# Attention, logit sums, routing and weight splits at other places of a fused attention and two-layer mixture kernel

### Which function is being tuned?

```python
# attention, 4 batches x 8 heads x 576 rows x 64
q_s = softmax(q, over the 64 columns)
k_s = softmax(k, over the 576 rows)
kv  = einsum('bhsd,bhse->bhde', k_s, v)   # 64 x 64 per head
x   = q_s @ kv                            # -> 2304 x 512
# first layer, d_ff 1536
x = (sigmoid(x @ w_gate) * (x @ w_val)) @ w_out
# second layer, 8 experts, d_ff 1024, capacity 576
logits = x @ w_route                               # 2304 x 8
expert = argmax(logits); gate = softmax(logits)[expert]
# token i gets the next free place of its expert's 576
y = relu(places @ w1[e]) @ w2[e]
out[i] = gate[i] * y[expert[i], place[i]]
```

### What was edited?

Seven edits. (1) The attention of pair p begins at place 8p + 2 in place of 8p + 4, and an empty place stands between C and D0, so pre to C come two places earlier and D0, D1 one. (2) The logit sums are done one per place from place 2 to 25 (two per place from 2 to 13 in tile 5), in place of six groups of four; S, R, Z, N, W stand later. (3) From the second tile on, the even column parts of x use the bank `rank_ps` in place of `attn_ps`. (4) The splits of the first expert's weights stand at other places. (5) In the first `hidden`, ACT writes the Relu to a buffer (`h_act`, two slots), then its high part from there; POOL computes the low part from the buffer, and PE waits for the buffer write only. (6) The last tile's 24 logit sums run on DVE without anything between them. (7) `rank_sums` and `counts` of the last tile stand at other points of the first expert's `result`.

In the diff's second half stand, in this order, POOL's loop after its last tile, ACT's `first_hidden`, DVE's logit sums, PE's wait in `hidden`, and PE's `result`.

```diff
-            for at_, kinds_ in enumerate((("pre",), ("A",), ("B",), ("E", "K"), ("Q",), ("C",), ("D0",), ("D1",))):
-                place_ = 8 * p_ + at_ + 4
+            for at_, kinds_ in enumerate((("pre",), ("A",), ("B",), ("E", "K"), ("Q",), ("C",), (), ("D0",), ("D1",))):
+                place_ = 2 + 8 * p_ + at_
-        SUMS = {(0, 2): [("L", 0)], (1, 0): [("L", 1)], (1, 2): [("L", 2)], (2, 0): [("L", 3)], (2, 2): [("L", 4)], (3, 0): [("L", 5)]}
-        ROUTING = {**SUMS, (3, 2): [("S", 0)], (4, 1): [("R", 0)], (5, 0): [("Z", 0)], (5, 2): [("N", 0)],
-                   (6, 0): [("W", 0)], (6, 1): [("W", 1)], (6, 2): [("W", 2)]}
-        LAST_ROUTING = {**SUMS, (3, 1): [("S", 0)], (3, 2): [("Z", 0), ("R", 0)], (4, 1): [("N", 0)],
-                        (4, 2): [("W", 0), ("W", 1), ("W", 2)]}
+        ROUTING = {(8, 2): [("S", 0)], (9, 1): [("R", 0)], (9, 2): [("Z", 0)], (10, 2): [("N", 0)],
+                   (11, 0): [("W", 0)], (11, 1): [("W", 1)], (11, 2): [("W", 2)]}
+        LAST_ROUTING = {(4, 2): [("S", 0)], (5, 0): [("Z", 0)], (5, 1): [("R", 0)], (5, 2): [("N", 0)],
+                        (6, 0): [("W", 0)], (6, 1): [("W", 1)], (6, 2): [("W", 2)]}
+        for x_ in range(TC * E):
+            for table_, place_ in ((ROUTING, 2 + x_), (LAST_ROUTING, 2 + x_ // 2)):
+                table_.setdefault((place_ // 3, place_ % 3), []).insert(x_ % 2 if table_ is LAST_ROUTING else 0, ("L", x_))
-        FIRST_SPLITS = {(4, 2): ("w1", 0), (5, 2): ("w2", 0), (6, 2): ("w1", 1), (7, 2): ("w2", 1),
-                        (8, 2): ("w1", 2), (9, 2): ("w2", 2), (10, 2): ("w1", 3), (11, 2): ("w2", 3)}
-        LAST_LOGITS = [0, 1, 2, 1, 2, 1, 2, 1, 2, 2, 2, 2, 2, 2, 2, 0]
+        FIRST_SPLITS = {(3, 2): ("w1", 0), (4, 2): ("w2", 0), (5, 2): ("w1", 1), (6, 2): ("w2", 1),
+                        (8, 2): ("w1", 2), (9, 0): ("w2", 2), (9, 2): ("w1", 3), (10, 2): ("w2", 3)}
...
+        def x_bank(u, c):
+            if u == 0:
+                return misc_ps if c % 2 else attn_ps
+            return misc_ps if c % 2 else rank_ps
...
+            for k in range(UNITS):
+                s, f = k // FC2, k % FC2
+                pool.wait_ge(h1_hi_set, k + 1)
+                main, whole = min(HALF * (s + 1), MAIN) - HALF * s, h_act[:, k % 2, 0:HALF]
+                low_part = pool.tensor_tensor(hid_lo[:, f, HALF * s:HALF * s + main], whole[:, 0:main],
+                                              hid_hi[:, f, HALF * s:HALF * s + main].bitcast(F32), ALU.subtract)
+                if main < HALF:
+                    low_part = pool.tensor_tensor(hid_lo_rest[:, f, :], whole[:, main:HALF], hid_hi[:, f, MAIN:SLOTS].bitcast(F32),
+                                                  ALU.subtract)
+                low_part.then_inc(h1_lo_set, 1)
...
+            def first_hidden():
+                for k in range(UNITS):
+                    s, f = k // FC2, k % FC2
+                    act.wait_ge(h1_summed, k + 1)
+                    if k >= 2:
+                        act.wait_ge(h1_lo_set, k - 1)
+                    act.activation(h_act[:, k % 2, 0:HALF], h1_ps[k % 2][:, 0:HALF], ACT.Relu).then_inc(h1_kept, 1)
+                    act.wait_ge(h1_kept, k + 1)
+                    act.activation(hid_hi[:, f, HALF * s:HALF * (s + 1)], h_act[:, k % 2, 0:HALF], ACT.Copy).then_inc(h1_hi_set, 1)
...
-            hidden(0, True)
+            for x in range(TC * E):
+                logit_sum(LAST, x)
             choose(LAST)
...
-                    if not (first and k < 2):
+                    if not first:
                         pe.wait_ge(h1_lo_set, UNITS * t + k - 1)
+                    elif k >= 2:
+                        pe.wait_ge(h1_kept, k - 1)
...
-            result(0, 0, lambda f: rank_sums(LAST) if f == 4 else None)
-            result(0, 1, lambda f: counts() if f == 2 else None)
+            result(0, 0, lambda f: rank_sums(LAST) if f == 0 else counts() if f == 6 else None)
+            result(0, 1)
```

More of the change, by code:

```diff
@@ L240, in linear_attention_moe_moe @@
         xd_turned, xd_hi_set, xd_lo_set = sem("xd_turned"), sem("xd_hi_set"), sem("xd_lo_set")
-        h1_summed, h1_hi_set, h1_lo_set = sem("h1_summed"), sem("h1_hi_set"), sem("h1_lo_set")
+        h1_summed, h1_kept, h1_hi_set, h1_lo_set = (sem(x) for x in ("h1_summed", "h1_kept", "h1_hi_set", "h1_lo_set"))
         y_summed, y_parted = sem("y_summed"), sem("y_parted")
@@ L654, in x_high @@
                     act.wait_ge(val_summed, FC * u)
-                act.activation(x_hi[:, c, :], (misc_ps if c % 2 else attn_ps)[:, 0:T], ACT.Copy).then_inc(x_hi_set, 1)
+                act.activation(x_hi[:, c, :], x_bank(u, c)[:, 0:T], ACT.Copy).then_inc(x_hi_set, 1)
             def split_piece(n):
@@ L713, in rows_high, with hidden @@
                 act.activation(xd_hi[:, c, HALF * s:HALF * (s + 1)], turn_ps[k % 2][:, 0:HALF], ACT.Copy).then_inc(xd_hi_set, 1)
-            def hidden(t, first=False):
+            def first_hidden():
[7 more added lines that the diff above has]
+                    act.activation(hid_hi[:, f, HALF * s:HALF * (s + 1)], h_act[:, k % 2, 0:HALF], ACT.Copy).then_inc(h1_hi_set, 1)
+            def hidden(t):
                 for k in range(UNITS):
@@ L718, in hidden @@
                     act.wait_ge(h1_summed, UNITS * t + k + 1)
-                    if k == 0 and not first:
+                    if k == 0:
                         act.wait_ge(y_summed, YC * t)
                     act.activation(hid_hi[:, f, HALF * s:HALF * (s + 1)], h1_ps[k % 2][:, 0:HALF], ACT.Relu).then_inc(h1_hi_set, 1)
[L722 to L726, removed]
+                    if k < KC:
+                        rows_high(t, KC + k)
+                    if k in SPLIT_W2:
+                        high(t, "w2", SPLIT_W2[k])
             def result(t, c):
@@ L757, in _ @@
             act.wait_ge(out_summed, TC * FC * TILES)
-            hidden(0, True)
+            first_hidden()
             logits_exp(LAST)
@@ L840, in x_low @@
                 dve.wait_ge(x_hi_set, KC * u + c + 1)
-                dve.tensor_tensor(x_lo[:, c, :], (misc_ps if c % 2 else attn_ps)[:, 0:T], x_hi[:, c, :].bitcast(F32),
+                dve.tensor_tensor(x_lo[:, c, :], x_bank(u, c)[:, 0:T], x_hi[:, c, :].bitcast(F32),
                                   ALU.subtract).then_inc(x_lo_set, 1)
@@ L920, in site @@
                 if u:
-                    for kind, half in routing(u).get((f, m), []):
+                    for kind, x in routing(u).get((f, m), []):
                         if kind == "L":
-                            for x in range(E // 2):
-                                logit_sum(u - 1, E // 2 * half + x)
+                            logit_sum(u - 1, x)
                         if kind == "S":
@@ L956, in rows_low, with hidden @@
                                   ALU.subtract).then_inc(xd_lo_set, 1)
-            def hidden(t, first=False):
-                x = 0
+            def hidden(t):
                 for k in range(UNITS):
@@ L971, in hidden @@
                     low_part.then_inc(h1_lo_set, 1)
[L972 to L980, removed]
+                    if k < KC:
+                        rows_low(t, KC + k)
+                    if k in SPLIT_W2:
+                        low(t, "w2", SPLIT_W2[k])
             def last_result(t):
@@ L1103, in x_of @@
             def x_of(u, c):
-                bank = misc_ps if c % 2 else attn_ps
+                bank = x_bank(u, c)
                 take(bank, x_lo_set, KC * u + c + 1)
```

1 line of the change is left out of this document (removed).

### What did one profiled run look like?

The page is one execution under the profiler, slowest core; times in us unless marked ns, Lnnn a source line. Parts: engine busy times, 40 slices in busy tenths (PEclk is TensorE's granted clock), DMA queues, the critical chain, the costliest instruction groups (busy, mean ns, idle before and its releaser), DMA issues.

```text
span 792.5 us, 11407 instructions
## 1 busy us (share of the span) xinstructions
PE 732.9 (92%) x4292; PEld 659.7 (83%) x4292; DVE 372.7 (47%) x873; ACT 284.9 (36%) x491; POOL 241.1 (30%) x216
## 2 busy tenths in 40 slices
PE   1899999999889998999999999899899799999996
PEld 1689898999778887789899989799798698997985
DVE  7754524720595436954375017422494351443532
ACT  2766543121234442444423122222333242433432
POOL 4577531231123421233212311233002551242202
PEclk9999999999999999999999999899999999999999
DMA  9982299600111221111010002151103624341331
GB/s 212 261 271 49 66 101 198 170 1 0 41 42 37 53 51 41 45 38 39 1 41 1 1 1 93 54 118 50 40 1 108 222 56 155 126 151 67 113 119 46
DMA packets 87990, 64.94 MB, mean 82 GB/s; under 512 B 47365, under 2 KB 77577, under 8 KB 87817
## 3 DMA queue, kind: packets, MB, share of 16 engines
q1 hardware_dynamic: 83592, 54.85, 28.2%
q0 software_dynamic: 4352, 9.49, 3.8%
HBM read 49.32 MB, written 15.00 MB: 81 GB/s over the span
## 4 chain that ended last, share of the span: by engine, by line
PE 77%; DVE 13%; issue 3%; DMA 2%; ACT 2%; POOL 1%; SPq 0%; POOLq 0%; DVEq 0%; ACTq 0%
PE val_ps L1063 8%; PE val_ps L1065 8%; PE val_ps L1064 8%; PE gate_ps L1063 7%; PE gate_ps L1065 7%; PE gate_ps L1064 7%; DVE product_buf L871 6%; PE acc_ps L1134 6%; PE acc_ps L1135 6%; PE acc_ps L1136 6%; PE acc_ps L1229 3%; PE acc_ps L1231 3%; PE acc_ps L1230 3%; DVE k_part L806 2%; PE attn_ps L1110 1%
## 5 line engine op out<-in xcount | busy, mean ns | idle before, releaser
L548 POOL TENSOR_TENSOR h_lo<-h_act,h_hi 128x384 fp32r<-128x384 f32 x72 | 77.6, 1078 | 298.7 <-ACT h_hi L697 293.9
L939 DVE TENSOR_TENSOR h_act<-val_ps,h_act 128x384 f32<-128x384 f32 x72 | 39.9, 554 | 201.4 <-PE val_ps L1065 201.3
L697 ACT ACTIVATE h_hi<-h_act 128x384 fp32r<-128x384 f32 x72 | 37.8, 525 | 259.9 <-DVE h_act L939 259.9
L871 DVE SCALAR_TENSOR_TENSOR product_buf<-row_buf,wr_all 128x512 bf16<-128x512 f32 x144 | 106.0, 789 | 0.1
L1063 PE MATMUL gate_ps<-x_hi,wg_hi 128*128 128x384 f32 x288 | 99.4, 345 | 0.0
L1063 PE MATMUL val_ps<-x_hi,wv_hi 128*128 128x384 f32 x288 | 98.3, 341 | 0.0
L1065 PE MATMUL gate_ps<-x_hi,wg_lo 128*128 128x384 f32 x288 | 97.7, 339 | 0.0
L1064 PE MATMUL gate_ps<-x_lo,wg_hi 128*128 128x384 f32 x288 | 97.5, 339 | 0.0
L1065 PE MATMUL val_ps<-x_hi,wv_lo 128*128 128x384 f32 x288 | 96.7, 336 | 0.0
L1064 PE MATMUL val_ps<-x_lo,wv_hi 128*128 128x384 f32 x288 | 96.5, 335 | 0.0
L1134 PE MATMUL acc_ps<-wo_hi,h_hi 128*128 128x512 f32 x216 | 91.1, 422 | 0.0
(11 more groups left out here) (178 smaller groups left out, 1430.7 us busy)
## 6 DMA issues: line engine op xcount, KB each, us to landing
w_raw<-in_moe_w SPq DMA_DIRECT2D x36, 512.0 KB, 6.0
k_buf<-in_k SPq DMA_DIRECT2D x16, 288.0 KB, 3.3
q_buf<-in_q SPq DMA_DIRECT2D x32, 144.0 KB, 4.1
v_buf<-in_v SPq DMA_DIRECT2D x32, 144.0 KB, 3.5
moe_rows<-row_buf SPq DMA_DIRECT2D x18, 256.0 KB, 2.1
out_rows<-zeros SPq DMA_DIRECT2D x1, 4608.0 KB, 24.3
wg_raw<-in_moe_w_gate SPq DMA_DIRECT2D x6, 512.0 KB, 7.8
wv_raw<-in_moe_w_val SPq DMA_DIRECT2D x6, 512.0 KB, 7.1
```

What stands on the lines that cost most here:

```text
L548: pool.tensor_tensor(h_lo[:, s, :], h_act[:, s, :], h_hi[:, s, :].bitcast(F32), ALU.subtract).then_inc(h_lo_set, 1)
L871: dve.scalar_tensor_tensor(out=product_buf[:, x % 2, :], in0=row_buf[:, g, :], scalar=1.0, in1=wr_all[:, e, :], op0=ALU.mult, op1=ALU.mult ...
L939: dve.tensor_tensor(h_act[:, s, :], val_ps[:, 0:T], h_act[:, s, :], ALU.mult).then_inc(gated, 1)
```

### What were the times without the change?

| | |
|---|---|
| device time, median of 3 | 796.74 us |
| device time of the profiled execution | 794.44 us |
| its span from first to last instruction | 792.5 us |
| PE busy | 732.9 us (92%) |
| DVE busy | 372.7 us (47%) |
| ACT busy | 284.9 us (36%) |
| POOL busy | 241.1 us (30%) |
| mean granted TensorE clock | 0.988 |
| chain of waits: PE's share | 77% |

### Faster or slower?

The kernel now needs 3.2% less time.

The changed kernel takes **771.42 us** (median of 4 runs, 770.29 to 771.68), the kernel before 796.32 in the same comparison (791.79 to 801.93). The ratio is 0.9681, 95% interval 0.9619 to 0.9744: faster, by more than 2% even at the upper end. I had said 776, with a range of 767 to 787. The profiled execution took 770.29 us with a span of 768.7, against 794.44 and 792.5: 23.8 us of span to account for, where my sum had 19.5.

The account below looks back on a forecast made before the run. PE's own work sets the time; its idle time and the half-speed clock behind it can be won. 10.4 + 1.3 - 0.5 + 6.2 + 2.9 - 0.8 = 19.5 off 794.44 gives 774.9, set at 776 us, range 767 to 787.

Parts of the forecast that it names:

- the forecast's own 770 to 781: Whole kernel: the main case, a time of 770 to 781 us around 776; chance 0.52.
- Attention and sums: Tiles 0, 2 and 3: PE's idle time falls from 20.8 to 10.4 us, so 10.4 us won.
- A: Attention step on PE in step 1, waiting for the k maxima: 0.3 us idle.
- B of pair 0: Attention step on PE waiting for `k_max` in step 1: 1.7 us idle in tiles 2 and 3, 2.2 in tile 0.
- C: Attention step on PE at (2,1) in tiles 2 and 3, due before ACT ends K: 0.8 us idle.
- B of pair 3: Attention step on PE at (9,1), waiting while `choose` stands between q maxima and `k_max`: 0.5 us idle.
- The clock: Half-speed stretch at 316.5 goes, 1.3 us won; half of one new stretch put at -0.5; none expected after 1.8 us idle.
- Routing in tile 5: Tile 5: PE's 3.2 us wait for `choose` and 3.0 us of clock go, 6.2 us won.
- Weight splits: First rows: PE's wait for the low part shrinks by 1.5 us and 1.4 of clock goes, 2.9 us won.
- First hidden: First hidden and next gather: POOL falls 2.7 us back beside DVE's sums, delaying exp and slots; -0.8 us.
- The early gather: Rival: list and slots come early, so the 4.7 us gather wait and 1.5 of clock go, 770 us; chance 0.15.
- The lock: First hidden: DVE's sums and POOL's low parts shut each other out, a sum taking 1.50 us in place of 0.6.

Follow-up runs that it names:

- experiments 1: Kernel before with only the attention moved two places earlier, logit sums still in groups of four: ratio 1.0001 to the kernel before.
- Experiment 2: Kernel before with only one logit sum per place and S, R, Z, N, W later, attention at its old places: 772.77 us, ratio 0.9739.
- experiment 7: Changed kernel with the attention one place earlier still, at 8p + 1: 762.99 us, ratio 0.9581 to the kernel before.
- experiment 10: Changed kernel with DVE's 24 last-tile sums held until POOL has written its last low part: 787.59 us, one run.
- experiments 6: Changed kernel with the attention back at its old places, all other edits kept: 764.52 us, ratio 0.9592 to the kernel before.
- experiment 8: Changed kernel with SP issuing the second expert's first-layer weight loads only once the slots have landed: 772.05 us, ratio 0.9678 to the kernel before.
- Experiment 9: Changed kernel with attention at 8p + 1, plus the last tile's exp after the fourteenth unit and earlier rank sums and counts: 758.40 us, ratio 0.9542 to before.
- experiment 3: Kernel before with only the first hidden's low parts on POOL, the last tile's sums alone on DVE and counts moved: ratio 1.0038.

### Why the prediction held, and where it was off

The time fell inside the range and inside the forecast's own 770 to 781, 4.6 us below the number. Step by step:

- **Attention and sums.** The direction, the engines and the new wait were as told, and `k_max` at B is confirmed as the wait that replaces the one for the maxima (experiments 1, 2, 7). Sizes: A 0.2 for 0.3; B of pair 0 1.4 for 1.7, in tile 0 1.9 for 2.2; C 0.5 for 0.8; B of pair 3 1.0 for 0.5; in tile 0 no wait in the other pairs, where 0.7 was set. B's waits together are 6.6 us, the very sum of the prediction, but by misses that cancel: 1.0 less in step 1, 1.0 more at pair 3. That is luck. `choose`, priced at 1.8 us, took 2.3 there, because its subtraction on DVE (line 908, from 268.48 us) took 1.47 us beside POOL's subtraction for q (line 513, 268.45 to 269.92), where experiment 10 has it at 0.18 alone. Together 8.2 us stay where I had 10.4, so 12.6 were won. What made the other steps smaller was not separated.
- **What I failed to ask.** The steps say that `pre` at place 2 puts B behind a sum and behind `choose`. I priced it and did not ask whether edit 1 was worth its price at all. It wasn't: edit 2 alone gives 21.3 us, and the change without edit 1 is 6.9 us faster on the median. The "10.4 won" is a large gain by edit 2 less a loss by edit 1.
- **The clock.** The cold stretch at 316.5 went, the one in tile 0 came (1.6 us; I had put half of one), the two of tile 5 and the first rows went. That none follows 1.6 to 1.8 us of idle held in the first rows of after and failed in tile 0, behind 1.88 us. In the first rows it is no rule either: in experiment 7 a stretch does follow the same 1.6 us. The 1.4 us of clock in this term came true in after and in four other runs with the new splits (9.29 to 9.31 us), not in experiments 6 and 7 (10.84 and 10.57).
- **Routing in tile 5.** 6.0 for 6.2: the wait for `choose` is gone, and the clock of 0.57 with it.
- **Weight splits.** 3.2 for 2.9; the low part waits 1.6 where I had 1.8, plus 0.7.
- **First hidden: a term that was mis-sized.** I had -0.8, the measured stretch is 58.59 against 58.63. The step that failed is the count and the pace of the held-up units: "five sums ahead", 1.3 a unit, nine left, and "POOL falls 4.5 x (2.2 - 1.6) = 2.7 us back". Alone, POOL's operation takes 0.82, for the 0.8 worked out from the earlier trace rows. But six sums ran ahead of POOL's first unit and twelve in the first eight units (1.5 a unit), which left six for three units, not nine for 4.5; and a unit of two parts with two sums in it took 1.81 (559.96 to 561.77), not 2.2, as part of POOL's 0.67 + 0.32 passes beside a sum. POOL fell back 0.7 us (5.5 for the three units in place of 4.8), and made it up. The last of the 24 sums ended 4.7 us ahead of the result. What that would give is lost, as told, behind ACT's last unit: the exp begins 2.40 us after the result does, 1.92 before. Counted from the start of the result, with before in brackets, the slots come at 4.58 (4.83), the list at 8.6 (10.9), the slot fetch at 14.8 (13.8), the first gather at 22.1 (21.3). The earlier list did not help: the fetch came 1.0 us later all the same. In experiment 8, with the weight loads held back, it came at 13.7, as early as in before, which fits a delay by the loads that the earlier list lets go.
- **The early gather** (0.15, 770 us) needed the exp to be earlier than it was. Experiment 9 shows that this rival was one edit away: with the exp two units sooner, nearly half of the wait went (3.8 to 2.1 us).
- **Tiles 1 and 4** are 0.26 us shorter each, which no term had. Experiment 2 has the same 78.1 us, so it comes with edit 2; why is open.

The lock: a sum alone takes 0.68 or 0.69 us and beside POOL's low part 1.29, while POOL's goes from 0.82 up to 1.33. This is what "SBUF — State Buffer" of the Trainium skill, section "Who interferes with whom", says of a VectorE instruction with two SBUF inputs and a GpSimd instruction that reads SBUF; experiment 10 agrees, since both effects vanish together. If one waits for the other's rest once, the two together, 0.82 + 0.69 = 1.51 us, bound each span; the longest, 1.33 and 1.35, lie under it.

**Open**: why a half-speed stretch follows a given wait in one execution and not in another; what the x bank is worth beside edit 1; whether edits 5 to 7 cost the 0.4% that they measured alone.

### What carries over to other kernels?

When work that an engine does in its own order is moved, ask what stands between the two halves of a chain that goes to PE and back (maxima, turn, `k_max`, spread), not only when the chain begins: one place was worth 8 us here, and a change that is faster as a whole can hold a part that costs. Spread filler work one piece per slot, so that no chain ever has more than one piece ahead of it. Where a serial chain waits for an engine whose main work has the slack, put the chain's operation two units earlier there; ordering the transfers differently moved the wait, starting the chain sooner took nearly half of it.

### What I had not expected of the hardware

- **The same wait is followed by half speed in one execution and not in another.** In the profiled execution of before no half-speed stretch follows tile 2's wait of 3.7 us, while the same wait in tile 2 of experiment 3, in the same code, cost 1.7 us more. In after one follows a wait of 1.88 us in tile 0, as the first line below shows, and none the two of 1.4 us. The 1.6 us wait of the first rows went without one in after (clock 1 over 9.28 us) and with one in experiment 7 (0.84 over 10.54 us).
- **A small fetch lands by what else is moving.** The slots of one expert came 2.3 us after POOL's request with the weight loads held back, and 5.9 with them under way.

```profile
45.93 0.28 PE L1105 MATMUL attn_ps<-ident,k_max 128*96 128x128 f32 x1 [1.88 <-DVE k_max L838]
213.37 0.28 PE L1105 MATMUL attn_ps<-ident,k_max 128*96 128x128 f32 x1 [1.36 <-DVE k_max L838]
```

The changed kernel with the attention at 8p + 1 and the early exp (758.40 us) is the best version measured, 1.4 points below the change in ratio to before.
